# Fused attention and two MoE layers on one core: seven products of a token pair summed in PSUM, with the in-between sums taken off GpSimd

## What was changed

In the five pairs the products of one bank are now accumulated by TensorE itself: P6, P7 and P4 are added on top of P1 in one bank, P3 on top of P5. ScalarE copies the intermediate states that are needed elsewhere (P1 alone, P5 alone, P1+P6), so it has one copy more in a group. VectorE makes c11, c12 and c22 with one addition each, and c21 comes whole from the bank. The 240 elementwise operations that GpSimd did in the pairs (the sum c22, the second gate product, two of the curve subtractions, one low split) are gone or are done by VectorE; GpSimd keeps the loads of the weights and the weight sums. TensorE's order is new: the products are laid between halves of the down blocks, and at the turn the products of the first two wide groups are interleaved. The order of the operands is changed to suit. Of the ten sets of weight sums five instead of eight are made during the first tile, and the other five during the first pair. The curve and split work of each block is the same.

```diff
...
-PART_ORDER = (P1, P6, P5, P7, P2, P4, P3)
-TURN_ORDER = (P1, P5, P6, P7, P2, P3, P4)
+PART_ORDER = (P1, P5, P2, P6, P3, P7, P4)
+WIDE_ORDER = (0, 1, 3, 2)
 T4, B22, B11, B21, T1, T2, T3 = range(PARTS)
 B12 = PARTS
 X_PARTS = (B11, B12, B21, B22)
 X_DIFFS = (T1, T3, T2, T4)
-Y_DIFFS = (T1, T2, T3, T4)
+Y_DIFFS = (T3, T1, T2, T4)
 V_AT = (5, 8)
 V_LOW_AT = (6, 9)
-X_ORDER = (B11, T1, B21, T2, T3, B22, T4)
-Y_ORDER = (B11, B21, T1, T2, T3, B22, T4)
+X_ORDER = (B11, B21, T1, T2, T3, B22, T4)
+Y_ORDER = (B22, B11, B21, T1, T2, T3, T4)
...
-    EARLY_SETS = 8
+    EARLY_SETS = 5
...
-        u_sum, t_sum = (w_slots[:, 0, :], w_slots[:, 1, :]), w_slots[:, 2, :]
-        c12, c22 = w_slots[:, 3, :], w_slots[:, 5, :]
+        p1_copy, u_copy, p5_copy = w_slots[:, 0, :], w_slots[:, 1, :], w_slots[:, 2, :]
+        c11, c12, c22 = w_slots[:, 3, :], w_slots[:, 4, :], w_slots[:, 5, :]
...
+        turned_products = [(G, P1), (G, P2), (G, P5), (G, P6), (G + 1, P1), (G, P3), (G, P7), (G + 1, P2), (G, P4),
+                           (G + 1, P5), (G + 1, P6), (G + 1, P3), (G + 1, P7), (G + 1, P4)]
...
-            n = {P1: i % 2, P2: i % 2, P6: 1 - i % 2, P5: 2, P3: 2, P7: 3, P4: 3}[part]
-            return ring[:, n, :]
+            return ring[:, {P5: 2, P3: 2, P2: 3}.get(part, i % 2), :]
...
+        def sum_of(i, k):
+
+            return (c11, c12, part_bank(i, P4), c22)[k]
...
-            def gate_second(p, f):
-                slot = act[:, gated_slot(f, 1), :]
-                pool.wait_ge(curve_ready[1], unit_count(p, f, 1))
-                pool.wait_ge(c22_ready, unit_count(p, f, 1))
-                nc.gpsimd.tensor_tensor(slot, c22, slot, ALU.mult).then_inc(unit_made[1], 1)
-
-            def low_last(p, g):
-                pool.wait_ge(unit_hi[3], wide_count(p, g))
-                nc.gpsimd.tensor_tensor(h_lo[:, wide_slot(g, 3), :], act[:, 3, :], f32(h_hi[:, wide_slot(g, 3), :]),
-                                        ALU.subtract).then_inc(unit_lo[3], 1)
-
-            def both_sums(p, i):
-                n = group_base(p) + i + 1
-                pool.wait_ge(sum_u, n)
-                pool.wait_ge(sum_t, n)
-                if i == G:
-                    pool.wait_ge(unit_made[1], n - 1)
-                elif n > 1:
-                    pool.wait_ge(*(curve_ready[3], wide_count(p, i - G - 1)) if i > G else
-                                 (curve_ready[3], wide_count(p - 1, WIDE_GROUPS - 1)) if i == 0 else
-                                 (unit_made[1], n - 1))
-                    if i == 0 or i > G:
-                        pool.wait_ge(unit_made[3], wide_base(p) + max(i - G, 0))
-                nc.gpsimd.tensor_tensor(c22, u_sum[i % 2], t_sum, ALU.add).then_inc(c22_ready, 1)
+            load_group(1, 2)
...
             def pair(p):
                 for i in range(GROUPS):
-                    if 0 < i < G:
-                        gate_second(p, i - 1)
-                    both_sums(p, i)
-                    load_group(*(p, i + 2) if i + 2 < GROUPS else (p + 1, i + 2 - GROUPS))
-                    if i == 0 and p > 1:
-                        low_last(p - 1, WIDE_GROUPS - 1)
-                    if p == 1 and 0 < i <= 2 * (SETS - EARLY_SETS):
-                        c = EARLY_SETS + (i - 1) // 2
-                        if i % 2 == 1:
+                    if p > 1 or i > 0:
+                        load_group(*(p, i + 2) if i + 2 < GROUPS else (p + 1, i + 2 - GROUPS))
+                    if p == 1 and i < 2 * (SETS - EARLY_SETS):
+                        c = EARLY_SETS + i // 2
+                        if i % 2 == 0:
                             add_sums(c)
                         else:
                             split_sums(c)
-                    if i >= G:
-                        g = i - G
-                        if g > 0:
-                            low_last(p, g - 1)
-                        pool.wait_ge(curve_ready[3], wide_count(p, g))
-                        nc.gpsimd.tensor_tensor(act[:, 3, :], c22, act[:, 3, :], ALU.subtract).then_inc(unit_made[3], 1)
-                        pool.wait_ge(curve_ready[1], unit_count(p, i, 1))
-                        nc.gpsimd.tensor_tensor(act[:, 1, :], c12, act[:, 1, :], ALU.subtract).then_inc(unit_made[1], 1)
...
             def copy_p1(p, i):
                 n = group_base(p) + i
-                if n >= 2:
-                    act_e.wait_ge(c12_ready, n - 1)
-                    act_e.wait_ge(c21_ready, n - 1)
-                    act_e.wait_ge(c22_ready, n - 1)
+                if n >= 1:
+                    act_e.wait_ge(c11_ready, n)
                 act_e.wait_ge(product_done, products(p, i, P1))
-                nc.scalar.copy(u_sum[i % 2], part_bank(i, P1)).then_inc(p1_copied, 1)
+                nc.scalar.copy(p1_copy, part_bank(i, P1)).then_inc(p1_copied, 1)
 
             def copy_p5(p, i):
                 n = group_base(p) + i
                 if n >= 1:
                     act_e.wait_ge(c22_ready, n)
                 act_e.wait_ge(product_done, products(p, i, P5))
-                nc.scalar.copy(t_sum, part_bank(i, P5)).then_inc(p5_copied, 1)
+                nc.scalar.copy(p5_copy, part_bank(i, P5)).then_inc(p5_copied, 1)
+
+            def copy_u(p, i):
+                n = group_base(p) + i
+                if n >= 1:
+                    act_e.wait_ge(c12_ready, n)
+                act_e.wait_ge(product_done, products(p, i, P6))
+                nc.scalar.copy(u_copy, part_bank(i, P6)).then_inc(u_copied, 1)
...
+            def gated_group(p, i):
+                copy_p1(p, i)
+                if i > 0:
+                    cast_block(p, i - 1, 0)
+                elif p > 1:
+                    cast_block(p - 1, GROUPS - 1, 2)
+                copy_p5(p, i)
+                if i == 0 and p > 1:
+                    x_operand(p - 1, (T4,))
+                if i == V_LOW_AT[0]:
+                    cast_pair_v(2 * p + 1, TILE if p < PAIRS else SHORT)
+                if i == V_LOW_AT[1] and p < PAIRS:
+                    cast_pair_v(2 * p + 2, TILE)
+                curve_of(p, i, 0, ACT.Silu)
+                copy_u(p, i)
+                curve_of(p, i, 1, ACT.Silu)
+                cast_block(p, i, 1)
...
+                else:
+                    if g > 1:
+                        copy_p1(p, i)
+                    cast_block(p, i - 1, 2)
+                    copy_p5(p, i)
+                    (next_x(p, g) if p < PAIRS else last_x(g))
+                    copy_u(p, i)
...
+                curve_of(p, i, 0, ACT.Tanh)
+                curve_of(p, i, 1, ACT.Tanh)
+                cast_block(p, i, 0)
+                curve_of(p, i, 3, ACT.Tanh)
+                cast_block(p, i, 1)
+                curve_of(p, i, 2, ACT.Tanh)
+                cast_block(p, i, 3)
...
-            def add_u(p, i):
-                dve.wait_ge(p1_copied, group_base(p) + i + 1)
-                dve.wait_ge(product_done, products(p, i, P6))
-                nc.vector.tensor_tensor(u_sum[i % 2], u_sum[i % 2], part_bank(i, P6), ALU.add).then_inc(sum_u, 1)
-
-            def add_t(p, i):
-                dve.wait_ge(p5_copied, group_base(p) + i + 1)
-                dve.wait_ge(product_done, products(p, i, P7))
-                nc.vector.tensor_tensor(t_sum, t_sum, part_bank(i, P7), ALU.add).then_inc(sum_t, 1)
-
-            def make_c21(p, i):
-                dve.wait_ge(sum_u, group_base(p) + i + 1)
-                dve.wait_ge(product_done, products(p, i, P4))
-                nc.vector.tensor_tensor(part_bank(i, P4), u_sum[i % 2], part_bank(i, P4), ALU.add).then_inc(c21_ready, 1)
+            def make_c11(p, i):
+                n = group_base(p) + i
+                if n > 0:
+                    dve.wait_ge(*(unit_made[0], n) if i == 0 or i > G else (curve_ready[0], n))
+                dve.wait_ge(p1_copied, n + 1)
+                dve.wait_ge(product_done, products(p, i, P2))
+                nc.vector.tensor_tensor(c11, p1_copy, part_bank(i, P2), ALU.add).then_inc(c11_ready, 1)
 
             def make_c12(p, i):
                 n = group_base(p) + i
                 if n > 0:
+                    dve.wait_ge(*(unit_made[1], n) if i == 0 or i > G else (curve_ready[1], n))
+                dve.wait_ge(u_copied, n + 1)
+                dve.wait_ge(product_done, products(p, i, P3))
+                nc.vector.tensor_tensor(c12, u_copy, part_bank(i, P3), ALU.add).then_inc(c12_ready, 1)
+
+            def make_c22(p, i):
+                n = group_base(p) + i
+                if n > 0:
                     if 0 < i <= G:
-                        dve.wait_ge(curve_ready[1], unit_count(p, i - 1, 1))
+                        dve.wait_ge(unit_made[1], n)
                     else:
-                        dve.wait_ge(unit_made[1], n)
-                dve.wait_ge(product_done, products(p, i, P3))
-                nc.vector.tensor_tensor(c12, u_sum[i % 2], part_bank(i, P3), ALU.add).then_inc(c12_ready, 1)
```

(177 more changed lines are left out.)

470 lines of the change are left out of this document (181 added, 289 removed).

## The program it belongs to

```python
def _attn_ref(q, k, v, tau):
    qn = q / (np.linalg.norm(q, axis=1, keepdims=True) + 1e-06)
    kn = k / (np.linalg.norm(k, axis=1, keepdims=True) + 1e-06)
    s = kn.transpose(0, 2, 1) @ qn / tau
    s = s - s.max(-1, keepdims=True)
    a = np.exp(s)
    a /= a.sum(-1, keepdims=True) + 1e-09
    return (v @ a).astype(np.float32)

def _moe_ref(x, w_gate, w_val, w_out, rms_g):
    rms = np.sqrt(np.mean(x * x, axis=-1, keepdims=True) + 1e-06)
    xn = x / rms * rms_g
    g = xn @ w_gate
    silu = g * (1.0 / (1.0 + np.exp(-g)))
    val = xn @ w_val
    return (silu * val @ w_out).astype(np.float32)

def _moe2_ref(x, w_in, w_out):
    h = x @ w_in
    g = h - np.tanh(h)
    return (g @ w_out).astype(np.float32)
```

## Baseline

| | before |
|---|---|
| median of 3 runs | 1285.56 us (1283.05 to 1286.39) |
| profiled execution: its own time, span | 1283.98 us, 1282.3 us |
| busy: TensorE matmul | 1172.4 us (91%) |
| busy: VectorE | 891.8 us (70%) |
| busy: ScalarE | 639.3 us (50%) |
| busy: GpSimd | 564.3 us (44%) |
| chain that ended last, by engine | PE 59%, DVE 16%, POOL 7%, issue 7%, DMA 5%, ACT 3% |

### Its profile

One profiled execution on the slowest core, in us unless ns is written; L12 is line 12 of the kernel. 1 busy time (PEld: TensorE's weight loads), 2 busy tenths in 40 slices (PEclk: granted clock), 3 DMA queues, 4 the chain that ended last, 5 costly groups with the idle time before them and its releaser, 6 DMA issues.

```text
span 1282.3 us, 15417 instructions
## 1 busy us (share of the span) xinstructions
PE 1172.4 (91%) x5018; PEld 943.0 (74%) x5018; DVE 891.8 (70%) x1305; ACT 639.3 (50%) x1081; POOL 564.3 (44%) x483
## 2 busy tenths in 40 slices
PE   9998779988889998889998888999888999899899
PEld 8876558866668886767886676888676788677798
DVE  6885977866567776576786666777657677755666
ACT  8754535555454455453455545445545344554322
POOL 4654748434444433443443443443344444245310
PEclk9998989998999998998999899999899999999999
DMA  9678795621226431224552122643122443222462
GB/s 375 207 243 264 268 239 193 188 99 66 99 68 178 149 132 66 90 74 105 171 152 99 65 99 72 174 148 132 66 89 76 117 159 131 99 99 82 100 170 89
DMA packets 142271, 176.12 MB, mean 137 GB/s; under 512 B 92400, under 2 KB 113008, under 8 KB 129392
## 3 DMA queue, kind: packets, MB, share of 16 engines
q0 software_dynamic: 17280, 115.35, 26.9%
q1 hardware_dynamic: 124480, 59.27, 16.6%
q10 hardware_dynamic: 432, 0.52, 0.1%
HBM read 147.98 MB, written 27.13 MB: 137 GB/s over the span
## 4 chain that ended last, share of the span: by engine, by line
PE 59%; DVE 16%; POOL 7%; issue 7%; DMA 5%; ACT 3%; SPq 2%; DVEq 0%; ACTq 0%; POOLq 0%
PE ring L2022 28%; PE y_acc L2004 12%; PE out_acc L2004 8%; DMA combined<-wg 4%; DVE h_lo L1702 3%; PE ring L2110 3%; POOL w_in L899 2%; PE y_acc L1935 2%; POOL h_lo L884 2%; DVE x_ops L1619 2%; DVE ring L1882 2%; PE ring L2038 1%; DVE ring L1718 1%; ACT act L1137 1%; DVE w_in L1713 1%
## 5 line engine op out<-in xcount | busy, mean ns | idle before, releaser
L2022 PE MATMUL ring<-x_ops,stream 128*128 128x512 f32 x1260 | 311.1, 393 | 11.7 <-DVE x_ops L1619 6.7
L899 POOL TENSOR_TENSOR w_in<-w_in 128x512 f32<-128x512 f32 x100 | 157.2, 1572 | 360.5 <-DVE w_in L1713 360.5
L2022 PE MATMUL ring<-y_ops,stream 128*128 128x512 f32 x840 | 232.9, 414 | 72.7 <-DVE h_lo L1702 61.3
L2022 PEld LDWEIGHTS ring<-x_ops,stream 128*128 128x128 f32 x1260 | 237.1, 189 | 65.7 <-issue 8.5
L2022 PEld LDWEIGHTS ring<-y_ops,stream 128*128 128x128 f32 x840 | 157.3, 195 | 134.8 <-DVE h_lo L1702 85.4
L1137 ACT ACTIVATE act<-w_in 128x512 f32<-128x512 f32 x140 | 88.5, 632 | 260.7 <-POOL h_lo L884 155.0
L2004 PE MATMUL y_acc<-h_hi,wd 128*128 128x512 f32 x560 | 206.5, 423 | 0.0
L2004 PE MATMUL out_acc<-h_hi,wd 128*128 128x512 f32 x560 | 188.8, 389 | 0.4 <-DVE h_lo L1702 0.4
L1702 DVE TENSOR_TENSOR h_lo<-act,h_hi 128x512 fp32r<-128x512 f32 x160 | 143.0, 894 | 47.8 <-ACT h_hi L1151 47.6
L2004 PEld LDWEIGHTS y_acc<-h_hi,wd 128*128 128x128 f32 x560 | 116.7, 208 | 30.8 <-DVE h_lo L1702 3.8
L1861 DVE TENSOR_TENSOR ring<-ring,act 128x512 f32<-128x512 f32 x40 | 28.0, 700 | 149.8 <-ACT act L1137 149.8
(11 more groups left out here) (288 smaller groups left out, 1923.6 us busy)
## 6 DMA issues: line engine op xcount, KB each, us to landing
stream<-combined POOLq DMA_DIRECT2D x100, 1024.0 KB, 5.1
combined<-wg SPq DMA_DIRECT2D x28, 512.0 KB, 5.9
stream<-combined POOLq DMA_DIRECT2D x20, 512.0 KB, 4.2
qk_in<-in_k_dram SPq DMA_DIRECT2D x9, 512.0 KB, 8.9
qk_in<-in_q_dram SPq DMA_DIRECT2D x9, 512.0 KB, 9.9
v_in<-in_v_dram SPq DMA_DIRECT2D x72, 64.0 KB, 2.4
combined<-wu SPq DMA_DIRECT2D x8, 512.0 KB, 5.2
w_in<-in_moe_w_out_dram SPq DMA_DIRECT2D x12, 256.0 KB, 3.9
```

The source lines that it names most:

```text
L899: nc.gpsimd.tensor_tensor(c22, u_sum[i % 2], t_sum, ALU.add).then_inc(c22_ready, 1)
L2022: ins = nc.tensor.matmul(part_bank(i, part), streamed(group_base(p) + i, s, w_part, at), made[:, 0 if x_part else 1, OPERAND[part], :], st ...
```

## Forecast, written ahead of the run

TensorE was taken to bound the pairs; about 50 us of low-split waits, 5 of next-pair waits, 8 at the first pair's start and some 20 of clock and gaps made about 83 us, or 1202 us, range 1178 to 1236.

## On the chip

The edit saved 10.4% of the run time.

| | before | after |
|---|---|---|
| median of 4 runs | 1285.67 us | 1150.68 us (1149.23 to 1154.9) |
| ratio after / before | | 0.896 (95% interval 0.893 to 0.899) |
| span of the profiled execution | 1282.3 us | 1153.0 us |
| TensorE matmul busy | 91% | 97% |
| mean granted TensorE clock | 0.963 | 0.995 |

The profiled execution of after is the longest of its four (1154.9 us), so that the two spans are 129.3 us apart.

A forecast was written before the change was run, and what follows sets the result against it.

The forecast's parts named there:

- TensorE bounds the gated groups, and the loss lies in the turn and the wide groups: Pairs: gated groups wait for nothing at 7.48 us; 33 us lost per pair, nearly all in turn and wide groups.
- 50 of the 62.8 us of waits for low splits and 5 of the 6.7 us for the next pair's operands come back, and 20 us of clock and short gaps: TensorE's waits in the pairs: about 50 and 5 us regained, plus some 20 us of slowed clock and short gaps.
- the term for clock and short gaps: TensorE: some 20 us regained from slowed clock and short gaps that go with the waits.
- The row of named waits: TensorE waiting for VectorE's low splits of wide blocks 62.8 us, layer two's operands 10.9 us, next pair's operands 6.7 us.
- the prediction's own balance: One pair takes 209.8 us, its 780 matmuls need 176.8 us at the gated pace, so 33 us are lost.
- The turn keeps its loss: The turn in each pair: no gain counted there.
- 8 us around the start of the first pair: Start of the first pair: 8 us gained, as sums of sets six to eight no longer come first.
- VectorE's low split gets faster without GpSimd beside it: VectorE's low split: 1.30 us beside a GpSimd operation, 0.68 us without one, so it should be faster.
- GpSimd's links of 1.3 us each are removed from the chains: Chains that TensorE waits for in the pairs: the change removes GpSimd's operations of 1.3 us each from them.
- The way to the other side: Copies and sums release P6, P3, P7, P4 inside groups; 1 us wait in each of 100 groups gives about 1302 us.
- the prediction's 7 us of 10.2 in a wide group: VectorE in a wide group: 11 operations, about 7 us of the group's 10.2 us.

## Looking back

### Why the prediction was right about the direction and wrong about the size

The prediction forecast 1202 us with a range of 1178 to 1236 us; the changed kernel took 1150.7 us. It argued from the right stage, but it put the turn at nothing and gave too little for slow matmuls and for the start of the first pair.

**Main cause.** In the kernel before, the pairs 2 to 4 each lost 31.5 us against TensorE's own pace (208.3 us from pair to pair, where 780 matmuls need 176.8 us), because the wide groups and the turn waited in chains through ScalarE, VectorE and GpSimd, and TensorE, kept waiting, ran part of the time at 1.2 GHz. The change left 4.3 us of it (181.1 us a pair). Over the whole kernel TensorE was idle for 74.7 us less, 58.8 us of which had been waits for low splits, and the same 5018 matmuls kept it busy for 54.6 us less. The largest piece that could be isolated is the order of GpSimd's queue: its low split stood behind a sum, and ScalarE's tanh behind the split. Turning round these two operations in the kernel before, and nothing else, brought it from 1283.4 to 1238.8 us. Giving back one PSUM bank before the cast and the split, on top of this, brought 1222.1 us. The other way round, making eight and not five sets of weight sums early cost the changed kernel 12 us (1162.8 us), and taking the interleaving out of its turn 5 us (1155.8 us). These four pieces are 45, 17, 12 and 5 us, 79 of 135. They were measured on two different kernels, so their sum is a rough account.

**TensorE bounds the gated groups, and the loss lies in the turn and the wide groups**: right. A gated group takes 7.48 us before and after, and from the second pair on its gain was under 1 us a pair.

**50 of the 62.8 us of waits for low splits and 5 of the 6.7 us for the next pair's operands come back, and 20 us of clock and short gaps**: the mechanism was right; the term for clock and short gaps was mis-sized. The waits fell from 62.8 to 4.0 us and from 6.7 us to nothing, a little more than said. But in the wide groups of pairs 1 to 4 alone the gain was 86.1 us, and only 49.8 us of it was idle time; 36.3 us were matmuls that came closer to each other. With the 11.4 us behind the turn of pair 5 this makes 97.5 us where the prediction had 75. The row of named waits was taken as the price, though the prediction's own balance, 33 us lost in one pair and so some 165 us in five, was twice its sum. Most of the difference is the clock: the granted clock was 0.93 in that stage of pair 2, and behind a wait of 2.37 us matmuls came 0.43 us apart instead of 0.227 us. Such distances stand 185 times in the trace before and 26 times after, and the clock of the whole kernel went from 0.963 to 0.995.

**"The turn keeps its loss"**: wrong, and this is the step that failed altogether. The five turns lost 32.7 us before and 12.2 us after, 20.5 us gained where the sum had nothing; in pair 2 it was 7.05 and 1.74 us. The waits for the operands of layer two fell from 10.9 to 1.7 us. The interleaving of the first two groups is 0.7 to 1.7 us of a pair's time: without it the changed kernel took 1155.8 us, and the waits for the operands stayed at 1.7 us. With GpSimd's two operations turned round in the kernel before, the turns of pairs 2 and 4 lost 5.5 and not 7.1 us. The rest goes with the new order of the operands and copies by exclusion; it was not tried alone.

**8 us around the start of the first pair**: too low. The first pair began 13.4 us earlier. With eight sets made early it began at 174.3 us and not at 163.1 us, so 11 us of the 13.4 are the sets. In return ten gated groups of the first pair took about 8.2 us each beside GpSimd's sums of the other five sets, where 7.48 us is the pace.

**VectorE's low split gets faster without GpSimd beside it**: right as a fact, with a part that the prediction did not see. The splits' 1.30 us in the gated groups cost nothing before, for those groups ran at TensorE's pace. But the new order needs them short: with 270 idle GpSimd operations in the changed kernel the mean of a split rose from 0.74 to 1.16 us, and the time to 1225.0 us. The Trainium skill, "SBUF — State Buffer", section "Who interferes with whom", says that a VectorE instruction with two SBUF inputs contends with a GpSimd instruction that reads SBUF, and one with a single SBUF input does not. By that rule the split should stretch and the sums from PSUM should not, and the trace agrees: 1.79 us for a split and 0.67 us for a sum beside the same GpSimd work.

**GpSimd's links of 1.3 us each are removed from the chains**: for three of them, that they are slow was not the cost. With two of the subtractions and the low split of each wide group back on GpSimd, 120 operations, the changed kernel took 1156.6 us, 6 us more. In the kernel before, the place of the low split in the queue had cost 45 us. For the sum c22 it is not shown: with the low split ahead of it ScalarE still waited 105.7 us for GpSimd's sums, and no run gave them back to GpSimd in the changed kernel.

**The way to the other side**, products that wait inside the group for copies and sums, did not come: after the change TensorE waits 10.9 us in all for c22, and 4.4 us for ScalarE's copies. VectorE had less room than the prediction's 7 us of 10.2 in a wide group, which left out the work on the next x: it was busy for 71.6 of 82 us in the wide stage of pair 2, and that was still enough.

**What stays open**: some 56 us of the 135. In the kernel before with GpSimd's two operations turned round, moving VectorE's low split ahead of its work on the next x gave nothing (1235.6 us against 1238.8), and together with the early bank it lost 16 us (1238.2 against 1222.1). So the best version of the old structure here still needed 194.3 us a pair against 181.1. Of these 13.2 us about 3.2 are the turn, 9.4 the wide groups and 0.6 the gated ones. The 9.4 us go with the sum c22 on VectorE, TensorE's down blocks in halves between the products, and the next x's work in two portions; none of these was tried alone, and which of them counts isn't shown.

### What to carry to other kernels

Price a change by the stretch's time against its own undisturbed pace (here 208.3 against 176.8 us), not by the sum of the named waits, and look at the busy time as well: the same 5018 matmuls took 54.6 us less of it once the waits were gone. When an engine waits long for an operation, look at what stood ahead of that operation in its own queue. Here GpSimd's low split sat idle for its operand for 2.3 us in all and was waited for 155 us: it stood in the wrong place. The wait isn't what the place costs, though. With the split moved ScalarE still waited 105.7 us, now for the sum, and the kernel gained 45 us. Before an engine is filled up in a tight order, check whose instructions it holds up: 270 GpSimd operations that nobody needed cost 74 us.

### What the runs showed of the hardware

A low split on VectorE whose operands are both in SBUF can be held up beside a GpSimd operation until this one ends. The timeline of the changed kernel in its first pair, where GpSimd makes weight sums:

```profile
188.28 2.73 POOL L854 TENSOR_TENSOR y_ops<-y_in,y_ops 128x1024 fp32r<-128x1024 f32 x1
...
189.28 2.29 DVE L1673 TENSOR_TENSOR h_lo<-act,h_hi 128x512 fp32r<-128x512 f32 x1
```

GpSimd ends at 191.01 us, the split at 191.57 us, 0.56 us later, and with GpSimd quiet the same split takes 0.68 us. In the kernel before, 61 of the 160 splits of such tiles by VectorE took over 0.8 us, from 0.82 to 1.87 us, and each of them ended 0.55 to 0.56 us behind the end of a GpSimd operation, however long it had lasted. So they were stopped rather than slowed. Not each one that overlaps is held: 89 took the usual 0.7 us beside GpSimd, and 88 of them had begun before its operation did. That alone doesn't settle it, for in the run with idle operations a split that began 0.18 us ahead of GpSimd's was held for 1.79 us. It was not expected that so short a stop, once or twice in a group, would cost 74 us in a kernel in which TensorE is 97% busy.
